# Linear attention with decay and two feed-forward layers on one core: units of 64 tokens of two batches instead of 128 tokens of one

**Profile.** The page is one execution under the profiler, slowest core; times in us unless marked ns, Lnnn a source line. Parts: engine busy times, 40 slices in busy tenths (PEclk is TensorE's granted clock), DMA queues, the critical chain, the costliest instruction groups (busy, mean ns, idle before and its releaser), DMA issues.

```text
span 1014.7 us, 13608 instructions
## 1 busy us (share of the span) xinstructions
PE 979.2 (97%) x5636; PEld 825.5 (81%) x5636; DVE 400.1 (39%) x599; ACT 308.7 (30%) x530; POOL 140.0 (14%) x140
## 2 busy tenths in 40 slices
PE   6689999999999999999999999999999999999998
PEld 6568778877887887887788888888888888888887
DVE  4357826544562645455366322222222222222221
ACT  3434432333233233333355322221221221221222
POOL 5254304222320421131000000000000000000000
PEclk8989999999999999999999999999999999999999
DMA  7535314120211112000143100100100100100000
GB/s 150 129 88 117 87 34 130 38 57 32 61 35 47 47 39 56 32 16 9 61 125 101 56 1 1 63 1 1 63 1 1 63 1 1 63 1 1 32 0 32
DMA packets 113021, 47.48 MB, mean 47 GB/s; under 512 B 80064, under 2 KB 111424, under 8 KB 112960
## 3 DMA queue, kind: packets, MB, share of 16 engines
q1 hardware_dynamic: 105680, 41.51, 16.2%
q10 hardware_dynamic: 7280, 5.11, 1.8%
HBM read 32.44 MB, written 9.44 MB: 41 GB/s over the span
## 4 chain that ended last, share of the span: by engine, by line
PE 93%; SPq 3%; DVE 2%; ACT 1%; DMA 1%; issue 1%; ACTq 0%; POOL 0%; POOLq 0%
PE bank L567 10%; PE bank L568 10%; PE bank L566 10%; PE bank L498 7%; PE bank L484 7%; PE bank L485 6%; PE bank L486 6%; PE bank L499 6%; PE bank L502 6%; PE bank L582 5%; PE bank L581 5%; PE bank L585 5%; PE bank L438 2%; PE bank L428 2%; PE bank L469 2%; PE bank L460 2%
## 5 line engine op out<-in xcount | busy, mean ns | idle before, releaser
L881 DVE TENSOR_TENSOR g_raw<-bank,g_raw 128x512 f32<-128x512 f32 x72 | 49.8, 691 | 283.5 <-PE bank L568 283.5
L568 PE MATMUL bank<-xT,weights 128*128 128x512 f32 x360 | 141.0, 392 | 0.0
L567 PE MATMUL bank<-xT,weights 128*128 128x512 f32 x360 | 140.9, 391 | 0.0
L566 PE MATMUL bank<-xT,weights 128*128 128x512 f32 x360 | 140.0, 389 | 0.0
L484 PE MATMUL bank<-xT,weights 128*128 128x512 f32 x288 | 115.3, 400 | 17.8 <-DVE xT L819 17.8
L498 PE MATMUL bank<-g_hi,weights 128*128 128x512 f32 x288 | 119.1, 413 | 0.0
L813 DVE TENSOR_TENSOR g_lo<-g_raw,g_hi 128x512 fp32r<-128x512 f32 x96 | 68.6, 715 | 124.1 <-ACT g_hi L612 124.1
L808 DVE TENSOR_TENSOR g_raw<-g_raw 128x512 f32<-128x512 f32 x96 | 79.6, 829 | 91.8 <-ACT g_raw L606 91.8
L485 PE MATMUL bank<-xT,weights 128*128 128x512 f32 x288 | 114.4, 397 | 0.0
L486 PE MATMUL bank<-xT,weights 128*128 128x512 f32 x288 | 114.2, 397 | 0.0
L612 ACT ACTIVATE g_hi<-g_raw 128x512 fp32r<-128x512 f32 x96 | 60.7, 633 | 173.2 <-PE bank L502 168.0
(11 more groups left out here) (95 smaller groups left out, 1366.7 us busy)
## 6 DMA issues: line engine op xcount, KB each, us to landing
rkv<-in_r SPq DMA_DIRECT2D x48, 96.0 KB, 2.6
rkv<-in_k SPq DMA_DIRECT2D x48, 96.0 KB, 2.7
rkv<-in_v SPq DMA_DIRECT2D x24, 192.0 KB, 3.2
x_dram<-x SPq DMA_DIRECT2D x6, 768.0 KB, 3.3
xT<-x_dram SPq DMA_DIRECT2D x6, 768.0 KB, 5.7
result<-x SPq DMA_DIRECT2D x5, 768.0 KB, 4.3
xT<-y_pad SPq DMA_DIRECT2D x48, 72.0 KB, 2.2
stage<-in_moe_w_out SPq DMA_DIRECT2D x15, 192.0 KB, 3.1
```

The lines of the kernel that those rows point to most:

```text
L566: nc.tensor.matmul(dst, hi, xT[:, q, HI, kt, :], start=(kt == 0), stop=False)
L567: nc.tensor.matmul(dst, hi, xT[:, q, LO, kt, :], start=False, stop=False)
L568: last = nc.tensor.matmul(dst, lo, xT[:, q, HI, kt, :], start=False, stop=(kt == KT - 1))
```

**Starting point.**

- median of the runs: 1017.24 us
- the profiled execution: 1017.04 us, its span 1014.7 us
- TensorE busy: 979.2 us (97%), mean granted clock 0.988
- DVE, ACT, POOL busy: 400.1, 308.7, 140.0 us
- first matmul of layer 1: at 54.5 us
- first layer ends, second begins: about 563 us

**Computes.**

```python
for t in range(S):
    cur = einsum('bhd,bhe->bhde', u[None] * kt, vt)
    y[:, :, t] = einsum('bhd,bhde->bhe', rt, state + cur)
    state = w[None, :, :, None] * state + einsum('bhd,bhe->bhde', kt, vt)
x = y.transpose(0, 2, 1, 3).reshape(B * S, H * D)      # 3072 x 384
x = square(relu(x @ w_in)) @ w_down                    # 384 -> 2048 -> 384
out = ((x @ w_a) * (x @ w_b)) @ w_out                  # 384 -> 1536 -> 384
```

**Change tried.** A unit is now 64 tokens of two batches: partitions 0 to 63 hold the tokens of one batch, 64 to 127 those of another. There are again 24 units, four to a block; a block is 128 tokens of every batch as before, two units (a half) for its first 64 tokens and two for the rest. A transpose gives both batches at once. The products are cut into four quarters of 64 x 64 of the array, by head of the pair and by batch, and have 64 columns (48 for the state) in place of 128. The heads of the second batch are loaded with each pair swapped. In `mix` the order becomes: old state, a wait of TensorE for its own last product (`state_read`), scores times v, and the new state last, with `take_y` and `keep_state` waiting for it. Loads (`load_half`, eight DMAs) and `repack` (six) are for two units. y_pad holds two units. The unit's place in the steps comes from a table; block 1's last two units are turned behind `down`. The tables of powers are for 64 tokens, w and u are loaded by ACT, EARLY is 4, 16 warming transposes are gone, and the stores are four DMAs a block, eight for the last. The core of the diff:

```diff
-    EARLY = 5
+    EARLY = 4
+    LEAVING = ALL - 2
+    TURN, LATER, SCORE, MIX, SPLIT = range(5)
+    beside = [{} for _ in range(5)]
+    def place(m, turns, later, splits):
+        for i in range(UNITS):
+            e, at = m * UNITS + i, (m - 1) * N1 + turns[i]
+            beside[LATER if i in later else TURN][at] = e
+            beside[SCORE][at + 1], beside[MIX][at + 2] = e, e
+            beside[SPLIT][(m - 1) * N1 + splits[i]] = e
+    place(1, [1, 4, 6, 8], [2, 3], [8, 9, 12, 13])
+    for m in range(2, BLOCKS):
+        place(m, [-3, 0, 3, 6], [], [4, 5, 10, 11])
...
+        def repack(eng, e, share, of):
+            m, cols = e // UNITS, slice(e % UNITS * P, (e % UNITS + 2) * P)
+            after(eng, up_done, N1 * (m - 1))
+            eng.wait_ge(y_made, e + 2)
+            done = x_landed[e // 2 % 2]
+            to = xT[:, m % 2, LO, :, :].bitcast(F32)
+            for a in range(share, 2, of):
+                eng.dma_start(to[a * D:(a + 1) * D, :, cols], y_pad[a * HP:a * HP + D, 0:KT, :]).then_inc(done, 16)
+            for at, tile, row, n in pieces[share::of]:
+                eng.dma_start(to[row:row + n, tile, cols], y_pad[at:at + n, KT, :]).then_inc(done, 16)
...
+            load_half(0)
+            load_half(2)
+            for i in range(STAGES):
+                load_weights(sp, i)
+            repack(sp, 0, 0, 1)
+            repack(sp, 2, 0, 2)
+            load_half(UNITS)
+            load_half(UNITS + 2)
...
-                    sp.dma_start(out_t[n, :, :, :], y_out).then_inc(y_stored, 16)
+                    for p in range(2):
+                        for i in range(2):
+                            sp.dma_start(out_t[2 * i + p, n, :, :, :], y_out[i * T:(i + 1) * T, p::2, :])\
+                                .then_inc(y_stored, 16)
...
+            QUARTERS = [(q, i) for q in range(2) for i in range(2)]
+            def score(e):
+                pe.wait_ge(scaled, 2 * (e + 1))
+                to = banks_of(e)
                 for g in range(PAIRS):
+                    for q, i in QUARTERS:
+                        rows, cols = slice(q * HP, q * HP + D), slice(i * T, (i + 1) * T)
+                        at = score_at(q) + g * T
+                        last = nc.tensor.matmul(to[cols, at:at + T], kT[rows, g, cols], rT[rows, e % 2, g, cols],
+                                                start=True, stop=True)
...
+                def y(g, q, i, n):
+                    at, row = y_at(i) + g * T, (q ^ i) * HP
+                    return to[row:row + n, at:at + T]
+                for g in range(PAIRS if e >= 2 else 0):
+                    for q, i in QUARTERS:
+                        rows, cols = slice(q * HP, q * HP + D), slice(i * T, (i + 1) * T)
+                        last = nc.tensor.matmul(y(g, q, i, D), state[rows, first_batch + i, g, :],
+                                                rT[rows, e % 2, g, cols], start=(g == 0), stop=False,
+                                                skip_group_check=True)
+                if e >= 2:
+                    last.then_inc(state_read, 1)
+                    pe.wait_ge(state_read, e - 1)
...
+                        last = nc.tensor.matmul(y(g, q, i, HP), v_head, scores[rows, e % 2, q, g, :],
+                                                start=False, stop=True, skip_group_check=True)
+                last.then_inc(y_mixed, 1)
+                if e < LEAVING:
                     pe.wait_ge(k_tail_made, e + 1)
...
                     down(n, f)
+                    if s in beside[LATER]:
+                        turn(beside[LATER][s])
...
+            for e in range(0, UNITS, 2):
+                if e > 0:
+                    turn(e)
+                    turn(e + 1)
+                score(e)
+                score(e + 1)
+                mix(e)
+                mix(e + 1)
...
+            make_matrices(0)
+            make_matrices(1)
+            take_y(0)
+            take_y(1)
+            make_matrices(2)
+            make_matrices(3)
+            x_hi(0)
+            x_hi(1)
             split_hi(act, 0)
+            take_y(2)
+            take_y(3)
+            repack(act, 2, 1, 2)
             split_hi(act, 1)
+            x_hi(2)
+            x_hi(3)
```

More of the change, by code:

```diff
@@ L125, in attention_ffn_kernel @@
[L125 to L130, removed]
+        pow_raw = g_flat[:, 0:BT].rearrange("p (x t) -> p x t", t=T)
+        tail_pow_t = g_flat[:, BT:2 * BT].rearrange("p (x t) -> p x t", t=T)
@@ new lines, in attention_ffn_kernel, with banks_of, both @@
+        hid = [bank_of(hid_banks, i) for i in range(2)]
+        acc2 = acc + [bank_of(att_banks, 2)]
+        prod = [bank_of(att_banks, i) for i in range(2)]
+        def banks_of(e):
+            return acc_banks if e < UNITS and e % 2 else att_banks
+        turned_rk = lambda e, i: bank_of(banks_of(e), i)
+        score_at = lambda q: q * 512
+        y_at = lambda i: i * 512
+        state_at = lambda i: i * 512 + PAIRS * T
+        def both(banks, at, n):
+            return banks[:, 0:1024].rearrange("p (i n) -> p i n", i=2)[:, :, at:at + n]
@@ new lines, in _ @@
+                                    .broadcast_to([P, 2 * PAIRS, T]), ALU.mult).then_inc(tail_pow_made, 1)
+            pool.wait_ge(u_loaded, 16 * 4)
+            diagonal(0)
+            diagonal(1)
+            pool.wait_ge(tail_made, 1)
+            tail(0)
+            tail(1)
+            diagonal(2)
+            diagonal(3)
+            tail(2)
+            decay(2)
+            tail(3)
+            decay(3)
+            for i in range(EARLY):
+                split_lo(nc.gpsimd, i)
+            for e in range(UNITS, ALL):
+                diagonal(e)
+                if e < LEAVING:
+                    tail(e)
+                pad_diagonal(e)
+                if e < LEAVING:
+                    decay(e)
@@ L418, in _, with turn @@
         @block.tensor
         def _(pe):
-            def turn(c, b, s=0, back=1):
-                e = chunk(c, b)
-                pe.wait_ge(rkv_loaded[b], LOADS * (c + 1))
-                after(pe, y_made, 2 * (e - back + 1))
-                after(pe, state_made, states_before(e - back + 1))
+            QUARTERS = [(q, i) for q in range(2) for i in range(2)]
+            def turn(e):
+                half_loaded(pe, e)
+                had = e - 1 if e < UNITS else e
+                after(pe, y_made, had)
+                after(pe, state_made, kept(had))
```

607 lines of the change are left out of this document (271 added, 336 removed).

**After the run.** New time over old: 0.963, so faster.

| | before | after |
|---|---|---|
| median of the runs | 1017.87 us (1017.13 to 1018.94, 4 runs) | 979.95 us (979.46 to 981.95, 4 runs) |
| span of the profiled execution | 1014.7 us | 977.5 us |
| first up-matmul of layer 1, same execution | 54.48 us | 46.14 us |

The ratio is 0.963, 95% interval 0.9614 to 0.9647. The time lies in the predicted range of 960 to 994, 9 us above the 971 forecast.

What follows compares the result with a forecast made beforehand. TensorE, busy 97% of the span, was taken to bound the kernel. The sum 1014.7 - 21.2 - 13.2 + 0.8 - 14 + 1.6 = 968.7, with 2.3 outside, gave 971 us; range 960 to 994.

Steps and rivals of the forecast that it cites:

- 1 quarters: First-layer attention products: four quarters run together, 0.058 us a quad, some 1.1 us less on each of 20 units; -21.2 us.
- 2 changes of block: First layer: earlier splits of x remove TensorE's wait at four of five changes of block; -13.2 us.
- 2 units 6 and 7 turned behind down(): Block 1's last two units: their DVE sum and scalings end 3.3 us behind down(), not wholly covered; +0.8 us.
- 3 before the first up-matmul: Loads and block 0's attention: first up-matmul at 40.5 us where it was 54.48; -14 us, bounds -8 and -18.
- 4 stores: End of the kernel: eight last store issues in place of four of 0.45 us; +1.6 us, bounds 0.5 and 2.
- Issue sets the pace: Rival for the quarter products: a quad takes 0.09 us, +1.1 us on each of 20 units, 993 us; 12%.
- pairs only: Rival for the quarter products: only two quarters run at a time, each group doubles, +35, 1006 us; 8%.
- exclusion: Rival for the quarter products: quarters exclude each other, each pass by itself, +106, 1077 us, slower than before; 4%.
- the state group as pairs: Rival for the state product: row tiles can't share one bank, so it runs as pairs, +0.46 on 20 units, 980 us; 8%.
- The first keeps it: First change of block: block 1 splits at 12 and 13, x_hi queues behind square_hi(15), so some 3.0 us of wait stays.
- a start past 46: Sign set beforehand: first up-matmul expected near 40.5 us; a start past 46 would make the forecast wrong.
- The first half has landed by 9.7: Start of the kernel: 1.18 MB a half at some 200 GB/s take 5.9 us, so the first half lands by 9.7.

Runs made afterwards that it cites:

- experiment 3: Changed kernel with the score loops swapped, so all four pairs of one quarter follow one another before the next quarter: 998.67 us (one run).
- experiment 1: Changed kernel with block 1's last two splits of x at steps 11 and 12 in place of 12 and 13: 974.93 us.
- experiment 4: Changed kernel with block 2's units turned at -2, 1, 4, 7 and split at 5, 6, 11, 12, each a step later for the turns: 975.97 us (one run).
- experiment 7: Changed kernel with units of blocks 2 to 5 turned at 0, 3, 6, 9 and split at 7, 8, 12, 13: 989.40 us (one run).
- experiment 5: Changed kernel with the last block's stores as four issues of 128 rows in place of eight of 64: 991.78 us.
- Experiment 6: Changed kernel with u's four loads moved from ACT's queue to SP's, behind the first half's loads: 978.95 us.
- experiment 11: Changed kernel with v's two loads ahead of those of r and k in each half: 980.33 us (one run).
- Experiment 10: The kernel of experiment 9 with 52 more transposes that nobody reads ahead of the first unit: 971.73 us.
- Experiment 8: Changed kernel with 24 transposes that nobody reads between and behind the scores of block 0's second pair of units: 980.84 us.
- Experiment 9: Changed kernel with block 1's last splits a step earlier, u's loads behind the first half's, and three of eight last stores issued by ACT: 972.18 us.
- experiment 2: Kernel before the change, with each split of x one step earlier: 1002.09 us, ratio 0.9847 to the kernel before.

**Why the prediction was right in sign and range, and 9 us off.**

The spans, term by term. Measured values are differences of step lengths and marks in the two traces:

| term | predicted | measured |
|---|---|---|
| 1 quarters | -21.2 | -24.2 |
| 2 changes of block | -13.2 | -9.5 |
| 2 units 6 and 7 turned behind down() | +0.8 | +0.6 |
| 3 before the first up-matmul | -14 | -8.3 |
| second layer | 0 | +1.0 |
| 4 stores | +1.6 | +3.1 |
| sum | -46.0 | -37.3 (span 37.2) |

**Quarters: right, and worth a little more.** A group of 32 passes came at 0.62 to 0.69 where I said 0.66 with the hand-over, and a quad of 64 columns took the 0.058 of my sum, so four quarters run together. A unit gained 1.27. My parts came to 1.18, and the cut from there to 1.1 was not needed: sixteen mixes lost 0.79, two 0.65 and two 0.29 (they have tail products now), the score steps 0.48. The wait for `state_read` cost what I said: in the records the last state pass starts at 219.99 and the first with v at 220.30, 0.30 apart, where the tail products follow those with v after 0.04. *Issue sets the pace* wanted 0.09 a quad, and the quads came every 0.058, in the tail every 0.046; *pairs only* (0.92) and *exclusion* (1.86) are out, and experiment 3 shows how far from here serial passes lie. The time alone could not have told this: *the state group as pairs* stood at 980, where the kernel came in, and its group took 0.64 us all the same.

**The rule on banks did not hold here.** The state product's two row tiles write one bank on different partitions and take 0.64 us for x32, where pairs would be 0.92. The Trainium skill (TensorEngine Tiling (Array Packing), Gotcha 1: PSUM Pressure) has different row tiles excluded from one bank at a time; the measurement decides against it for this use.

**Changes of block: four right, the first wrong.** "The first keeps it", I wrote, at some 3.0, as if the wait stood by itself. The failed step is that I priced POOL's work per unit as fitting in three steps, and did not ask what lies beside it. Moving block 2's first turn to -3 wakes POOL in the very step in which DVE owes g_lo and the last split: 0.69 becomes 1.54, 0.55 becomes 1.34, the idle stretch lengthens and brings the lower clock. 6.70, not 3.0. Experiments 1, 4 and 7 show it three ways: with the split moved 5.0 us come back, with POOL's work moved 4.0, and with POOL idle there the same late split costs 3.87. DVE's scaling of rT beside POOL's L414 kept its 0.68, though; its input is in PSUM. The Trainium skill (SBUF — State Buffer, Who interferes with whom) has DVE and GpSimd hold one shared port pair in turn, for DVE when both its inputs are in SBUF. By that rule g_lo waits till POOL's L389 is through at 127.53 and ends 0.69 later. The trace agrees but for 0.14 us: it ends 0.55 later, at 128.08, and in experiment 4 0.54 behind POOL's L390. POOL pays as well: its L392, which begins inside g_lo, takes 1.32 us, and 1.00 in block 0.

**The start: the largest miss, three links of it.** I had 9.7 + 23.5 + 5.6 + 1.7 = 40.5; the trace has 13.1 + 26.8 + 6.2 = 46.1. By my own sign, a start past 46, this part was wrong. And 46.14 is the best of five profiles with the same code up to there: experiments 1, 4, 5 and 7 have 48.68, 47.23, 48.24 and 47.59.
- *"The first half has landed by 9.7"* failed. I took 200 GB/s from the earlier trace rows; the changed kernel moves 150 to 160 there. Experiment 6 finds 1.0 us in u's place in the queue, experiment 11 that packets slow from 16 to 30 ns once several DMAs of this form have been issued, whichever tensor they carry. Why the loads of before did not slow in the same way stays open; they went over 128 rows each, these over 64.
- *The two pairs of units* took 3.3 us longer. A part is the lower clock: the profile has it in the first transposes and again from 30 to 36 us. Experiment 10 takes the first part away, and from first transpose to last product its 25.3 us is the shortest of all, 0.7 less than in the changed kernel. Experiment 8 kept the clock up from 32 to 36 us, but it fell from 28 to 32 instead. What the rest of the 3.3 is stays open.
- *Copy to split*: 6.2 for 5.6, as said, and good: both queues issue side by side. My 1.7 of hand-overs were in the links already.

The bound that I gave, -8 to -18, held it at its very end, and by luck: it was set for a slow last copy, and that copy was fast.

**Stores: the count was right, the size was not.** I took 0.45 us an issue from the earlier trace rows; an issue of 64 rows took 0.60 behind the first, so twice as many cost 4.98 in place of 1.81. Experiment 9 got 1.5 back by a second queue.

**The second layer** costs 0.17 us more a block with its code unchanged: the steps of 6.17 and 6.19 behind the old turn of the block are 6.24 and 6.23 now. Its cause wasn't tried.

What the change is made of: of its 37 us 24 come from the quarters, 9.5 from where the splits stand (experiment 7 gives 7.9 of it back in its steps) and 8 from the start, less 4 at the stores and in the second layer. The second part needed no quarters: the old kernel has 16 us to gain there by experiment 2.

**What to carry to other kernels.**

Small products on an array tile overlap only if neighbours in the queue sit in different quarters, so put the loop over quarters innermost. When work is moved to another step, list what every engine does in the step that it lands in; an engine off the critical path slows the one beside it exactly where that one is late. A stall of TensorE costs its own length and then the stretch at the lower clock, so the last splits belong a step before they are due.

**What the runs showed of the hardware that I had not expected.**

- DVE beside POOL: a subtraction of two SBUF operands 0.69 us alone, 1.54 to 1.58 beside POOL's product; a scaling out of PSUM 0.68 either way. POOL's product that begins inside such a subtraction took 1.32 to 1.34 us, and 1.00 where none ran.
- A copy whose outermost axis has two entries moved with a DMA share of 0.13, and cost 12 us at the very end.
- An issue of 64 rows (0.60 us) is dearer than one of 128 (some 0.45).
- Passes of 64 columns in one quarter start 52 to 59 ns apart. Passes in four quarters start 6 to 7 ns apart, and the next four 58 ns behind, even where two row tiles write one bank.
- Profiled executions of kernels with the same prologue took 26.0 to 27.9 us from the first transpose to the last product of block 0, with the granted clock falling in different places. Nothing under some 2 us at the start can be read from one profile.
